# Attention stage of a fused kernel: head order in a pair's fourth tile, and value products in four stretches

### Which function is being tuned?

```python
scores = scale * np.matmul(q, k.transpose(0, 1, 3, 2))      # B=4, H=8, S=576, D=64
scores = scores + bias.transpose(2, 0, 1)[None, :, :, :]
scores = scores - np.max(scores, axis=-1, keepdims=True)
attn = np.exp(scores)
attn = attn / (np.sum(attn, axis=-1, keepdims=True) + 1e-09)
return np.matmul(attn, v).astype(np.float32)
...
h = a * b @ w3            # a = x @ w1, b = x @ w2; then out = h @ w_out
...
ye = h @ w2[e]            # per expert: h = relu(x[mask] @ w1[e]), scaled by two gates
```

### What does the change do?

In tile 3 the second head comes before the first, for the scores, the bias and the exponential. Of the former pair's value products for the second column group, key tile 2 moves from step 1 to step 0, and step 1 has none. In step 1, TensorE does `prep` ahead of the scores of tile 4; ScalarE does `prep_up` between the two exponentials of tile 3. In step 2, VectorE does `add_bias` of tile 4 ahead of `sums` of tile 3, and TensorE's scores of the next pair's tile 0 wait for `add_bias` of tile 4.

```diff
-    MIX = {0: (1, 1, (0, 1)), 1: (1, 1, (2,)), 2: (1, 1, (3, 4)), 3: (0, 0, (0, 1, 2)), 4: (0, 0, (3, 4))}
+    MIX = {0: (1, 1, (0, 1, 2)), 1: (1, 1, ()), 2: (1, 1, (3, 4)), 3: (0, 0, (0, 1, 2)), 4: (0, 0, (3, 4))}
...
+    def heads(qt):
+        return range(units(qt)) if qt != 3 else (1, 0)
+    def place(qt, e):
+        return tuple(heads(qt)).index(e) + 1
...
 # ScalarE, pair
                     if qt < QT - 2 or not last:
-                        exp(*later(n, par, qt, 2), 0)
-                    if qt == 2 and not last:
-                        prep_up(n + 1, 1 - par, 1)
-                    if qt < QT - 2 or not last:
-                        exp(*later(n, par, qt, 2), 1)
-                    if qt == 1 and not last:
-                        prep_up(n + 1, 1 - par, 0)
+                        nxt = later(n, par, qt, 2)
+                        for i, e in enumerate(heads(nxt[2])):
+                            exp(*nxt, e)
+                            if i == 0 and qt in (1, 2) and not last:
+                                prep_up(n + 1, 1 - par, qt - 1)
...
 # VectorE, pair
-                    if more:
+                    if more and qt != 2:
                         sums(*later(n, par, qt, 1))
                     if most:
-                        add_bias(*later(n, par, qt, 2), 0)
-                        add_bias(*later(n, par, qt, 2), 1)
+                        nxt = later(n, par, qt, 2)
+                        for e in heads(nxt[2]):
+                            add_bias(*nxt, e)
+                    if qt == 2:
+                        sums(*later(n, par, qt, 1))
                     keep(n, par, qt)
...
 # TensorE, pair
                     if qt == 1:
-                        pe.wait_ge(biased, (n * QT + qt + 2) * 2 + 1)
+                        if not last:
+                            pe.wait_ge(qk_in[1 - par], ((n + 1) // 2 + 1) * 16 * QK_LOADS)
+                            pe.wait_ge(biased, (n * QT + qt + 2) * 2 + place(3, 1))
+                            prep(n + 1, 1 - par, 0)
+                        pe.wait_ge(biased, (n * QT + qt + 2) * 2 + place(3, 0))
                         for e in range(2):
                             scores(*later(n, par, qt, 3), e)
-                        if not last:
-                            pe.wait_ge(qk_in[1 - par], ((n + 1) // 2 + 1) * 16 * QK_LOADS)
-                            pe.wait_ge(biased, (n * QT + qt + 2) * 2 + 2)
-                            prep(n + 1, 1 - par, 0)
                     elif qt < QT - 3 or not last:
-                        for e in range(2):
-                            pe.wait_ge(biased, (n * QT + qt + 2) * 2 + e + 1)
+                        for e in heads((qt + 3) % QT):
+                            pe.wait_ge(biased, (n * QT + qt + 2) * 2 + place((qt + 2) % QT, e) if qt != 2 else (n * QT + QT) * 2)
```

More of the change, by code:

```diff
@@ L520, in exp @@
             def exp(n, par, qt, e):
-                if e == units(qt):
-                    return
                 w = (par + qt) % 2
-                act.wait_ge(biased, n * 2 * QT + 2 * qt + e + 1)
+                act.wait_ge(biased, n * 2 * QT + 2 * qt + place(qt, e))
                 act.activation(t[:, w, e, :], t[:, w, e, :], ACT.Exp, bias=tmin[:, w, e:e + 1], scale=-1.0,
@@ L582, in add_bias @@
             def add_bias(n, par, qt, e, first=False):
[L583 to L586, removed]
+                w, u = (par + qt) % 2, n * 2 * QT + 2 * qt + place(qt, e) - 1
+                if n % B == 0:
                     dve.wait_ge(bias_in[qt], (n // B + 1) * 16 * BIAS_LOADS)
@@ L721, in mix @@
                 c0, c1 = GROUPS[grp]
-                if tiles[0] == 0 and n * 2 + grp:
+                if 0 in tiles and n * 2 + grp:
                     pe.wait_ge(o_ev, n * 2 + grp)
@@ L735, in mix @@
                             last = pe.matmul(psO[e * D:(e + 1) * D, whole:c1 - c0], vraw[:, par, kt, e, :], pt[:, par, FULL, c0 + whole:c1], start=False, stop=True)
-                if tiles[-1] == QT - 1:
+                if QT - 1 in tiles:
                     last.then_inc(mixed, 1)
@@ L741, in pair @@
                     back, grp, tiles = MIX[qt]
-                    turn(n, par, qt, first and qt == 0, values=grp == 0 and tiles[0] == 0)
+                    turn(n, par, qt, first and qt == 0, values=qt == 3)
                     if qt == 2 and not last:
```

### What does the profiler show before the change?

The page is one execution under the profiler, slowest core; times in us unless marked ns, Lnnn a source line. Parts: engine busy times, 40 slices in busy tenths (PEclk is TensorE's granted clock), DMA queues, the critical chain, the costliest instruction groups (busy, mean ns, idle before and its releaser), DMA issues. The chain is left out here.

```text
span 976.4 us, 19583 instructions
## 1 busy us (share of the span) xinstructions
PE 932.0 (95%) x7064; PEld 752.2 (77%) x7065; DVE 458.9 (47%) x1078; ACT 450.8 (46%) x891; POOL 304.5 (31%) x359
## 2 busy tenths in 40 slices
PE   4999999999999998999999999999699999999996
PEld 1555676666666667999999999998487887788874
DVE  6888567878787785501111111124645115511133
ACT  6667457777777774312121212124245225522243
POOL 0000067777777775202020202021222222222221
PEclk8999999999999999999999999999799999999998
DMA  6743642634526322100000000040464216511110
GB/s 204 225 156 116 192 111 70 181 88 128 144 67 177 80 58 87 44 34 1 33 0 32 0 32 0 31 174 22 150 269 161 96 33 206 200 53 43 43 34 26
DMA packets 109829, 92.87 MB, mean 95 GB/s; under 512 B 66685, under 2 KB 84223, under 8 KB 109760
## 3 DMA queue, kind: packets, MB, share of 16 engines
q1 hardware_dynamic: 106240, 81.19, 27.2%
q0 software_dynamic: 3520, 10.75, 3.2%
HBM read 71.58 MB, written 21.12 MB: 95 GB/s over the span
## 5 line engine op out<-in xcount | busy, mean ns | idle before, releaser
L1215 PE MATMUL psS<-mid,big 128*128 128x384 f32 x1152 | 201.3, 334 | 2.2 <-ACT big L962 1.9
L1215 PEld LDWEIGHTS psS<-mid,big 128*128 128x128 f32 x1152 | 199.6, 188 | 2.6 <-DVE mid L1029 2.0
L496 POOL TENSOR_TENSOR prob<-t,rinv 128x576 f32<-128x576 f32 x128 | 144.1, 1147 | 183.5 <-DVE rinv L615 183.5
L946 POOL TENSOR_TENSOR hlo<-prod,hhi 128x384 fp32r<-128x384 f32 x48 | 49.2, 1024 | 235.9 <-ACT hhi L979 235.9
L525 ACT ACTIVATE t<-t,tmin 128x576 f32<-128x576 f32 x144 | 110.0, 767 | 5.7 <-DVE tmin L592 5.7
L592 DVE CUSTOM_DVE_ANT_1 t<-psS,bias_t 128x576 f32<-128x576 f32 x144 | 104.4, 762 | 8.7 <-PE psS L668 7.4
L1447 DVE TENSOR_TENSOR htl<-psTO,hth 128x512 fp32r<-128x512 f32 x42 | 29.0, 691 | 145.4 <-ACT hth L1400 145.4
L1042 DVE TENSOR_TENSOR prod<-left,psS 128x384 f32<-128x384 f32 x48 | 26.6, 554 | 149.1 <-PE psS L1215 148.2
L668 PE MATMUL psS<-k,q 64*128 64x288 f32 x512 | 81.1, 435 | 0.9 <-ACT k L518 0.7
L727 PE MATMUL psTO<-pt,vraw 128*64 128x320 f32 (+1 forms) x512 | 79.3, 421 | 0.6 <-ACT xT L540 0.6
L979 ACT ACTIVATE hhi<-prod 128x384 fp32r<-128x384 f32 x48 | 25.2, 525 | 108.3 <-DVE prod L1042 108.3
(11 more groups left out here) (214 smaller groups left out, 1768.5 us busy)
## 6 DMA issues: line engine op xcount, KB each, us to landing
xT<-in_moe_w SPq DMA_DIRECT2D x56, 512.0 KB, 5.8
bias_scratch<-bias_t SPq DMA_DIRECT2D x12, 886.5 KB, 4.6
qraw<-in_q SPq DMA_DIRECT2D x64, 128.0 KB, 2.4
bias_t<-bias_scratch SPq DMA_DIRECT2D x16, 288.0 KB, 3.4
x_scratch<-x SPq DMA_DIRECT2D x18, 256.0 KB, 2.0
kraw<-in_k SPq DMA_DIRECT2D x32, 128.0 KB, 2.3
vraw<-in_v SPq DMA_DIRECT2D x32, 128.0 KB, 2.2
bias_t<-bias_scratch SPq DMA_DIRECT2D x16, 256.0 KB, 3.8
```

The lines of the kernel that those rows point to most:

```text
L496: pool.tensor_tensor(prob[:, w, e * S:(e + 1) * S], t[:, w, e, :], rinv[:, w, e:e + 1].broadcast_to([P, S]), ALU.mult).then_inc(normed, 1)
L946: pool.tensor_tensor(hlo[:, f, :], prod[:, f % 2, :], hhi[:, f, :].bitcast(F32), ALU.subtract).then_inc(h_lo, 1)
L1215: end = pe.matmul(o, w[:, i, k, f * P:(f + 1) * P], x[:, k, :], start=(z == 0), stop=(z == len(ops) - 1))
```

### How long did it take before?

| | |
|---|---|
| time, median of 3 runs | 975.92 us |
| the profiled execution's own time | 978.27 us |
| its span in the trace | 976.4 us |
| TensorE (PE) busy over the span | 932.0 us (95%) |
| VectorE (DVE), ScalarE (ACT), GpSimd (POOL) busy | 458.9, 450.8, 304.5 us |
| in 163.4 to 363.0 us, within attention: PE, DVE, ACT, POOL busy, of 199.6 us | 196.56, 158.74, 150.82, 147.58 us |
| granted TensorE clock there | 1.00 |

### What was expected?

The prediction took TensorE to bind attention; its gain is lost in a wait for GpSimd, so the 15.44 us period grows by about 0.1 us, over 15 repeats +1.5 us, giving 977.4 us, range 973.2 to 980.2.

### What happened to the run time?

The kernel needs nearly the same time, 0.31% more.

The changed kernel took 980.2 us (median of 5 runs, 977.75 to 982.22) against 975.92 us before on the same chip: ratio 1.0031, 95% interval 1.0018 to 1.0045, so about 3.0 us more (1.8 to 4.4; the two medians lie 4.3 us apart, within that). It is slower, by more than the measurement is uncertain.

A forecast was written before the change was run, and what follows sets the result against it.

The forecast's parts named there:

- The delay of 0.54 us from four more product instructions: Step 0 on TensorE: four more product instructions take 0.54 us, so tile 1's transposes end and ScalarE's step 1 starts later.
- The chain over ScalarE and VectorE to GpSimd: Tile 3: second exponential at 272.74 after a 0.53 us copy, GpSimd's scaling 1.34 us later at 274.08, ending at 276.33.
- The handover from GpSimd to TensorE: Second half of tile 3's transposes waits for GpSimd, begins at about 276.4 instead of 276.3; period grows by about 0.1 us.
- Fifteen equal repeats: Attention's pairs: the period's growth of about 0.1 us counted over 15 repeats, +1.5 us.
- The 0.2 to 0.4 us won on TensorE: Each pair: one switch into and out of value products less, a shorter wait before q and k's second turning; 0.2-0.4 us.
- The rival, that GpSimd would be ready in time: Tile 3: shorter handovers or delay let 0.2 us per pair through, 3 us, 973 us; chance of over 0.2% faster 0.25.

### Why was the prediction right in its mechanism, and short in its size?

The forecast was a small loss, 977.4 us, of a likely range of 973.2 to 980.2; the measured ratio puts it at +3.0 us where +1.5 was forecast, and the median of 980.2 us stands at the range's upper end. The outcome, slower by more than 0.2%, had been given a chance of 0.35, behind 0.4 for a time within 0.2% of the kernel before.

The main cause: the value products of one more key tile stand in step 0 of each pair of heads, ahead of tile 1's transposes, and end them 0.53 us later. ScalarE, which waits for these, is late with the exponentials of tile 3, GpSimd with its scaling, and the second half of tile 3's transposes waits for GpSimd. The period from pair to pair grew from 15.44 to 15.62 us. With these products alone put back where they were, the kernel took 0.9958 of the time before (period 15.19 us); with the products moved and nothing reordered, 1.0084 (15.97 us). With GpSimd's scaling of tile 3 cut from 2.25 to 1.83 us and nothing else touched, the ratio fell from 1.0031 to 0.9996 and the period from 15.62 to 15.41 us. That isolates the wait.

Point by point:

- **The delay of 0.54 us from four more product instructions** was right: tile 1's last transpose came 3.56 us behind tile 0's, 3.03 before.
- **The chain over ScalarE and VectorE to GpSimd** (the copy of q and k between the exponentials costs another 0.53 us; GpSimd starts 1.34 us behind the second exponential) was right. Forecast on the time axis of the trace before: second exponential at 272.74, GpSimd at 274.08. Measured, with 0.20 added as tile 0's last transpose is at 266.77 and not 266.97: 272.73 and 274.08.
- **The handover from GpSimd to TensorE** is the first term that was too small. The forecast let the second half begin at about 276.4, some 0.07 us behind GpSimd's end, and so the period grow by 0.1. GpSimd's row ends at 276.13 and the first transpose of the second half starts at 276.28, 0.15 us later; on the time axis of before that is 276.48 where it was 276.32. The period grew by 0.18 us. The trace of the kernel before had this price: in its last pair GpSimd's scaling of tile 3 ends at 367.89 and the transpose that waits for it starts at 368.04. The Trainium skill (Perfetto Trace Analysis, section "GPSIMD Engine Instruction") puts the propagation of the semaphore behind the end that the profiler reports for a GpSimd instruction that writes a tensor; the gap of 0.15 us between the two rows agrees.
- **Fifteen equal repeats** is the second term. Only 14 of the 15 steps from pair to pair are alike, 14 x 0.18 = 2.5 us; the first took 15.31 us before and 15.07 changed. The last pair, which turns no further q and k and so had no time to win, took 0.54 us more by itself (11.68 against 11.14 us from tile 0's last transpose to tile 4's). With the products back where they were it still took 0.40 us more: there VectorE inverts tile 3's row sums behind `add_bias` of tile 4, which waits for GpSimd. That last reading is from the order in the timeline and was not tested by itself.
- **The 0.2 to 0.4 us won on TensorE** (one stretch of value products less, and a shorter wait before the second turning of q and k) was at its lower end. All of it came from the shorter wait: 0.50 us from tile 2's last transpose to it before, 0.29 after. The saved stretch gave 0.01: without its products the way from tile 1's last transpose to tile 2's was 0.54 us shorter, and with them the way from tile 0's to tile 1's was 0.53 longer. A separate stretch has a price: the four products of step 1 took 0.69 us to the start of TensorE's next work in the kernel before, against 0.54 us for the same four instructions within a longer stretch. But in the changed kernel the first transposes of q and k start 0.22 us behind tile 1's last transpose, where 0.11 us is seen when nothing holds them back (the second turning, with the products back in step 1); their wait is for VectorE's `add_bias` of tile 3, whose row ends at 270.40. That reading was not tested by itself. Against the kernel with the reordering alone, the stretch's 0.15 us did come out: from tile 1's last transpose to tile 2's it fell by 0.67 us (2.75 to 2.08), for 0.52 us more ahead of that. The Trainium skill (TensorEngine Tiling (Array Packing), section "Key Properties") says that a change of tiling mode drains TensorE; the 0.15 us between 0.69 and 0.54 agrees, as products stand at 128*64 and transposes at 64*128 in the rows.
- **A wait that the forecast left out**: the second head's scores of the next pair's tile 0 waited for ScalarE's second copy of q and k, so tile 3's transposes began 1.27 us behind the scores, not 1.08. It didn't set the outcome: with ScalarE's copy done earlier, alone, the period stayed, at 15.63 us; only with the scaling cut as well did it help, 15.33 us against 15.41 with the scaling cut alone.
- **The rival, that GpSimd would be ready in time** and 973 us come out, was wrong for this kernel, and is what happens with the products back in step 1: 0.42% under the kernel before (973.65 against 977.62 us).

So from tile 2's last transpose to tile 3's on TensorE: 0.21 us won before q and k, 0.19 lost at the scores, 0.21 lost between start and end of tile 3's transposes (0.73 us against 0.52), +0.19 in all.

### What carries over to other kernels?

Work put on the engine that binds is not neutral because its sum is unchanged: a stretch moved ahead of a result that another engine waits for delays the whole chain behind that result, and comes back where the chain ends. Before moving it, follow the chain (here transposes, exponentials, sums, scaling, transposes of two tiles later) and compare its end with the moment at which the binding engine needs it; slack under some 0.15 us is none, as the handover itself takes that. When two changes come together, undo each alone: here one gave 0.25 us in each pair and the other cost 0.43. A last or first round that lacks part of the work has other waits than the rest; read it from its own rows.

### What was not expected of the hardware?

- From the end of GpSimd's row to the transpose that waits for it took 0.15 us in the changed kernel (276.13 to 276.28), 0.16 us with ScalarE's copy first (278.19 to 278.35) and 0.15 us in the last pair of the kernel before (367.89 to 368.04). It includes the weight load that comes ahead of the transpose.
- TensorE's busy time in an equal stretch of attention rose by 2.8 us while its instructions became fewer, and the granted clock was 1.00 in both: waits were booked as work.
